# The first attention stage of a fused attention and two-FFN kernel: keys in four pieces, transposes copied by two engines, value sums placed whole

## What was changed

- The first batch's keys come in four pieces (14, 14, 12 and 8 groups of 16 keys) in place of three of 16, with the first queries ahead of the last piece. The first tile's near scores wait for the first piece and the queries, its far scores for all maxima.
- DVE, not ACT, copies the transposes of tiles 1, 3, 5 and 7. The transposes of tile 10 go to another PSUM bank and no longer wait for a copy; tile 11's wait for the copy of tile 9. TensorE's order of the last transposes and values changes. The new function `copied(s)`, not shown in the diff, gives the semaphore and count of the engine that copies tile s.
- The weights of unit 1 load behind the fifth value pair. Their sums are made by DVE right behind its mask of tile 11, not by POOL behind its normalising of tiles 8 to 10. The second batch's keys load once these weights are there, before once the fifth value pair was.
- The second batch's value sums are made like the first's (24 matmuls of 128 columns each, in place of 12 of 256), copied by ACT with four activations of a quarter row each to their own partitions, and placed by one DMA, not four, ahead of the loads of tile pair 7.
- ACT's and DVE's lists at the seam are in another order: two pieces of the second batch's key maxima go ahead of the low parts, `c11(0)` ahead of `x_sum(0, 1)`, and in phase 0 `w_lo_b` and a mask move.

The diff, cut to its core:

```diff
--- before.py
+++ after.py
@@ -32,9 +32,11 @@
+KSPLIT = (0, 14, 28, 40, 48)
+KPIECES = len(KSPLIT) - 1
...
@@ -72,6 +74,8 @@
+TRANS_DVE = (1, 3, 5, 7)
 SUMS_AT = ((0, 4), (4, 8), (8, TILES))
...
@@ -192,7 +195,9 @@
-        trans_ps = quads(X1)
...
+        def first_trans_ps(s):
+            return quads(AT1 if s == LAST_A - 2 else X1)
...
@@ -368,7 +382,7 @@
                 if b == 0:
-                    lo, hi = 16 * c + (c > 0), 16 * c + 17 + (c == 2)
+                    lo, hi = KSPLIT[c] + (c > 0), KSPLIT[c + 1] + 1 + (c == KPIECES - 1)
                     sp.dma_start(k_raw[:, lo:hi].rearrange("p n a j -> p (n a j)"),
...
@@ -394,16 +408,10 @@
                 sp.wait_ge(trans_done, LAST_A)
-                for j in range(4):
-                    late, y = divmod(j, 2)
-                    n = P - WIN - VHALF if late else VHALF
-                    row = WIN + late * VHALF
-                    part_of = v_part[BLOCK * j:BLOCK * j + n].unsqueeze(1).to_broadcast([n, 4, DM // 2])
-                    sp.dma_start(v_a[row:row + n, :, y * (DM // 2):(y + 1) * (DM // 2)], part_of).then_inc(v_late_sums, 16)
+                sp.dma_start(v_a[WIN:], v_sum[WIN:].unsqueeze(1).to_broadcast([P - WIN, 4, DM])).then_inc(v_late_sums, 16)
...
@@ -461,9 +469,10 @@
-            for c in range(3):
+            for c in range(KPIECES - 1):
                 load_k_raw(0, c)
             load_q(0)
+            load_k_raw(0, KPIECES - 1)
             load_w(0)
@@ -478,11 +487,11 @@
             load_v(3)
+            load_v(4)
             load_w(1)
-            load_v(4)
             load_v(5)
...
-            sp.wait_ge(v_first_loaded[4], 16)
+            sp.wait_ge(w_loaded[1], 32)
             for c in range(3):
@@ -495,8 +504,8 @@
             load_w(3)
+            place_late_sums()
             load_late(7)
-            place_late_sums()
             load_w(4)
@@ -528,29 +537,20 @@
-            def first_value_sums():
-                pe.wait_ge(sel_ready, 1)
+            def value_sums(b):
+                if b:
+                    pe.wait_ge(masked_ready, LAST_A - 1)
+                    pe.wait_ge(*copied(LAST_A - 1))
+                else:
...
@@ -560,15 +560,19 @@
                 if s == 0:
-                    pe.wait_ge(k_sum_ready, 3)
-                keys = k_raw[:, QT // SUB * s:QT // SUB * s + WSUBS], k_sum[:, 0]
-                for x in range(2):
-                    for k, lo, hi in ((keys[0], 0, WIN), (keys[1], WIN, COLS)):
-                        for half, row in ((0, 0), (1, 1), (1, 0), (0, 1)):
-                            a = pair_at(2 * row + x, half)
-                            rows = slice(row * D, row * D + D)
-                            last = nc.tensor.matmul(dst[half * QT:half * QT + QT, row, x * COLS + lo:x * COLS + hi],
-                                                    q[rows, r, a], k[rows, :, a], start=True, stop=True)
+                    pe.wait_ge(k_raw_loaded[0][0], 16)
+                near = k_raw[:, QT // SUB * s:QT // SUB * s + WSUBS], 0, WIN
+                far = k_sum[:, 0], WIN, COLS
...
+                order = ((0, near), (1, near), (0, far), (1, far)) if s == 0 else ((0, near), (0, far), (1, near), (1, far))
+                for i, (x, (k, lo, hi)) in enumerate(order):
+                    if s == 0 and i == 2:
+                        pe.wait_ge(k_sum_ready, KPIECES)
+                    for half, row in ((0, 0), (1, 1), (1, 0), (0, 1)):
+                        a = pair_at(2 * row + x, half)
+                        rows = slice(row * D, row * D + D)
+                        last = nc.tensor.matmul(dst[half * QT:half * QT + QT, row, x * COLS + lo:x * COLS + hi],
+                                                q[rows, r, a], k[rows, :, a], start=True, stop=True)
                 last.then_inc(scores_done, 1)
...
@@ -774,9 +778,13 @@
                     pe.wait_ge(selected, 1)
+                elif s == LAST_A - 2:
+                    pe.wait_ge(masked_ready, s + 1)
+                elif s == LAST_A - 1:
+                    pe.wait_ge(*copied(s - 2))
                 else:
-                    pe.wait_ge(prob_t_ready, s)
-                transposes(s, trans_ps)
+                    pe.wait_ge(*copied(s - 1))
+                transposes(s, first_trans_ps(s))
@@ -797,19 +805,19 @@
                 if s == 3:
-                    first_value_sums()
+                    value_sums(0)
             first_transposes(LAST_A - 3)
+            first_transposes(LAST_A - 2)
             first_values(8)
-            first_transposes(LAST_A - 2)
+            first_transposes(LAST_A - 1)
             first_values(9)
-            first_transposes(LAST_A - 1)
             first_values(10)
...
             p2(1)
-            late_value_sums()
+            value_sums(1)
@@ -863,7 +871,12 @@
                 act.wait_ge(v_sum_done, 2)
-                nc.scalar.activation(v_part[:], v_sum_ps[1][:, 0:DM // 2], ACT.Copy).then_inc(v_sum_ready, 1)
+                for done in v_first_sums:
+                    act.wait_ge(done, 16)
+                for j in range(4):
+                    last = nc.scalar.activation(v_sum[WIN:, j * QUARTER:(j + 1) * QUARTER],
+                                                v_sum_ps[1][BLOCK * j:BLOCK * j + BLOCK, 0:QUARTER], ACT.Copy)
+                last.then_inc(v_sum_ready, 1)
@@ -1039,20 +1052,20 @@
             for s in range(LAST_A):
-                if s >= 3:
-                    copy_trans(s - 3, trans_ps)
+                if s >= 3 and s - 3 not in TRANS_DVE:
+                    copy_trans(s - 3, first_trans_ps(s - 3))
                 exponentials(s)
...
                     w_hi_s(0)
+            copy_trans(LAST_A - 3, first_trans_ps(LAST_A - 3))
+            x_part_hi(0, X_B11)
+            copy_trans(LAST_A - 2, first_trans_ps(LAST_A - 2))
             first_copy_out(3)
-            copy_trans(LAST_A - 3, trans_ps)
-            x_part_hi(0, X_B11)
-            copy_trans(LAST_A - 2, trans_ps)
             x_part_hi(0, X_B21)
-            copy_trans(LAST_A - 1, trans_ps)
+            copy_trans(LAST_A - 1, first_trans_ps(LAST_A - 1))
             first_copy_out(4)
+            w_hi_a(1)
             first_copy_out(5)
-            w_hi_a(1)
             x_part_hi(0, X_B22)
...
@@ -1174,6 +1191,10 @@
+            def copy_trans(s, src):
+                dve.wait_ge(trans_done, s + 1)
+                nc.vector.tensor_copy(prob_t_of(s), src).then_inc(prob_t_dve, 1)
@@ -1215,6 +1236,8 @@
                 dve.wait_ge(x_hi_ready, x_hi_count(k, m))
+                if k == 0 and m == X_B21:
+                    dve.wait_ge(attn_done, 9)
                 nc.vector.tensor_tensor(x_lo[:, m], src, x_hi[:, m], ALU.subtract).then_inc(x_lo_ready, 1)
...
@@ -1326,26 +1349,29 @@
                 mask_scores(s)
+                if s - 3 in TRANS_DVE:
+                    copy_trans(s - 3, first_trans_ps(s - 3))
                 if s >= 1:
...
                     place_v_sum()
+            weight_sums(1)
             inverses(LAST_A - 1)
+            key_maxima(1, 0)
             x_part_lo(0, X_B11)
+            key_maxima(1, 1)
             x_part_lo(0, X_B21)
-            key_maxima(1, 0)
-            key_maxima(1, 1)
             w_lo_a(1)
-            dve.wait_ge(k_sum_ready, 5)
+            dve.wait_ge(k_sum_ready, KPIECES + 2)
             x_sum(0, 0)
+            c11(0)
             x_sum(0, 1)
-            c11(0)
+            x_sum(0, 2)
             x_part_lo(0, X_T2)
+            key_maxima(1, 2)
             x_part_lo(0, X_T1)
-            x_sum(0, 2)
-            key_maxima(1, 2)
+            x_sum(0, 3)
             x_part_lo(0, X_T3)
-            x_sum(0, 3)
             x_part_lo(0, X_B22)
@@ -1356,6 +1382,9 @@
                         c22(u - 1)
+                    if late and r == 1:
+                        w_lo_b(u)
+                        mask_scores(LAST_A)
                     if late and r >= 2:
@@ -1371,10 +1400,10 @@
                             w_lo_s(u + 1)
-                            w_lo_b(u + 1)
-                        elif r == 1:
-                            inverses(LAST_A)
-                        mask_scores(LAST_A + r)
+                        else:
+                            if r == 1:
+                                inverses(LAST_A)
+                            mask_scores(LAST_A + r)
                         if 0 < u < u1:
...
@@ -1492,15 +1519,13 @@
                 if 1 <= s <= 3:
-                    first_weight_sums(0, s - 1)
+                    first_weight_sums(s - 1)
                 elif s == 4:
...
                     first_w_lo_s()
-                elif 8 <= s <= 10:
-                    first_weight_sums(1, s - 8)
```

More of the change, by code:

```diff
@@ L34 @@
 VCH = S // P
+KSPLIT = (0, 14, 28, 40, 48)
+KPIECES = len(KSPLIT) - 1
 RING = 4
 SEL0 = WIN + (VCH - 1) * (P // BLOCK)
-VHALF = NB // 2
 MASKS = 3
@@ L161, in build @@
         v_sum = at("v_sum", 193536, [DM])
-        v_part = at("v_part", 195584, [DM // 2])
```

(59 more changed lines are left out.)

## What the kernel has to compute

```python
k_sum = k.reshape(B, H, nb, block, D).max(axis=3)
v_sum = v.reshape(B, H, nb, block, D).mean(axis=3)
scores_l_m = np.where(mask_l, scale * (q @ k.T), -1e9)            # near keys
scores_s = scale * np.einsum('bhsd,bhnd->bhsn', q, k_sum) + np.log(block)
a = softmax(concatenate([scores_l_m, scores_s], axis=-1))
x = matmul(a, concatenate([v, v_sum], axis=2))
g = x @ w_gate; x = ((g * sigmoid(g)) * (x @ w_val)) @ w_out      # layer 1
h = x @ w_in; x = where(h >= 1, h, where(h <= -1, 0, (h + 1) ** 2 / 4)) @ w_out2
```

## Where the time went without the edit

| | us |
|---|---|
| Time, median of 3 runs (lowest, highest) | 602.92 (602.81, 604.42) |
| The profiled execution, its own time | 597.77 |
| Its span | 596.0 |
| TensorE busy | 575.7 (97%) |
| DVE busy | 454.3 (76%) |
| ACT busy | 363.5 (61%) |
| POOL busy | 83.8 (14%) |

### One profiled run, no edit

The page is one execution under the profiler, slowest core; times in us unless marked ns, Lnnn a source line. Parts: engine busy times, 40 slices in busy tenths (PEclk is TensorE's granted clock), DMA queues, the critical chain, the costliest instruction groups (busy, mean ns, idle before and its releaser), DMA issues.

```text
span 596.0 us, 10664 instructions
## 1 busy us (share of the span) xinstructions
PE 575.7 (97%) x3960; PEld 538.0 (90%) x3960; DVE 454.3 (76%) x902; ACT 363.5 (61%) x734; POOL 83.8 (14%) x80
## 2 busy tenths in 40 slices
PE   3888999999999999999999999999999999999997
PEld 3766899999999999999999999998888999988886
DVE  5769788777586668888686668998998679979833
ACT  4986888889745465555545456665664456655532
POOL 3940331233300012222200000000000000000000
PEclk9999999999999999999999999999999999999999
DMA  9996634262121012223122112321211413012112
GB/s 331 229 308 184 175 116 127 78 196 71 37 71 54 35 38 75 79 76 133 62 72 60 48 36 71 124 89 53 69 57 35 149 65 123 2 50 73 56 53 107
DMA packets 31535, 57.64 MB, mean 97 GB/s; under 512 B 3196, under 2 KB 6012, under 8 KB 31484
## 3 DMA queue, kind: packets, MB, share of 16 engines
q1 hardware_dynamic: 31484, 56.96, 30.0%
HBM read 52.23 MB, written 3.15 MB: 93 GB/s over the span
## 4 chain that ended last, share of the span: by engine, by line
PE 91%; DVE 3%; ACT 3%; issue 1%; DMA 1%; POOL 0%; SPq 0%; ACTq 0%; DVEq 0%; POOLq 0%
PE ps L621 47%; PE ps L767 22%; PE ps L733 17%; PE ps L611 2%; PE ps L591 1%; ACT prob_s L883 1%; PE ps L584 1%; DMA k_raw<-k_t_dram 1%; PE ps L570 1%; DVE k_sum L1156 1%; DVE x_lo L1218 1%; DVE t_first L1211 1%; ACT x_hi L925 1%; DVE masked L1173 0%; PE ps L741 0%
## 5 line engine op out<-in xcount | busy, mean ns | idle before, releaser
L621 PE MATMUL ps<-x_hi,w_hi 128*128 128x384 f32 x560 | 190.5, 340 | 2.6 <-DVE part L1256 1.0
L621 PE MATMUL ps<-x_lo,w_hi 128*128 128x384 f32 x560 | 187.5, 335 | 0.0
L621 PE MATMUL ps<-x_hi,w_lo 128*128 128x384 f32 x560 | 187.4, 335 | 0.0
L621 PEld LDWEIGHTS ps<-x_hi,w_hi 128*128 128x128 f32 x560 | 105.1, 188 | 7.5 <-issue 3.2
L621 PEld LDWEIGHTS ps<-x_hi,w_lo 128*128 128x128 f32 x560 | 105.2, 188 | 0.1
L621 PEld LDWEIGHTS ps<-x_lo,w_hi 128*128 128x128 f32 x560 | 105.1, 188 | 0.0
L1003 ACT ACTIVATE wout_hi<-wout_raw 128x512 fp32r<-128x512 f32 x56 | 35.3, 631 | 92.4 <-PE ps L767 50.2
L767 PE MATMUL ps<-wout_hi,hid_lo 128*128 128x512 f32 x192 | 74.8, 389 | 0.0
L767 PE MATMUL ps<-wout_lo,hid_hi 128*128 128x512 f32 x192 | 74.8, 389 | 0.0
L767 PE MATMUL ps<-wout_hi,hid_hi 128*128 128x512 f32 x192 | 74.7, 389 | 0.0
L1279 DVE TENSOR_TENSOR wout_lo<-wout_raw,wout_hi 128x512 fp32r<-128x512 f32 x56 | 39.4, 703 | 40.4 <-ACT wout_hi L1003 40.2
(11 more groups left out here) (122 smaller groups left out, 898.9 us busy)
## 6 DMA issues: line engine op xcount, KB each, us to landing
w_raw<-w_dram SPq DMA_DIRECT2D x80, 256.0 KB, 3.0
wout_raw<-w_dram SPq DMA_DIRECT2D x56, 256.0 KB, 2.6
out_dram<-y_out SPq DMA_DIRECT2D x12, 256.0 KB, 2.1
v_s<-v_rows_dram SPq DMA_DIRECT2D x6, 384.0 KB, 8.9
v_a<-v_rows_dram SPq DMA_DIRECT2D x6, 384.0 KB, 3.9
v_tok_a<-v_rows_dram SPq DMA_DIRECT2D x3, 512.0 KB, 7.9
k_raw_b<-k_t_dram SPq DMA_DIRECT2D x3, 512.0 KB, 4.6
v_tok_b<-v_rows_dram SPq DMA_DIRECT2D x3, 512.0 KB, 8.2
```

The source lines that it names most:

```text
L621: last = nc.tensor.matmul(dst, lhs, rhs, start=start and kk == 0 and i == 0, stop=kk == 1 and i == 2, skip_group_check=not start)
```

## Timing with the edit

New time over old: 0.9963, so close to no change.

| | before | changed |
|---|---|---|
| Median of 22 executions each, taken side by side, us | 600.56 | 598.75 |
| Lowest and highest, us | 598.02 and 604.42 | 596.38 and 603.15 |
| Ratio, 95% interval | | 0.9963 (0.9945 to 0.9981) |

What follows compares the result with a forecast made beforehand. TensorE bounds the kernel, without gaps from 70 us on, so only earlier gaps can be won: 0.5 + 1.2 + 0.6 + 1.0 - 0.9, or 2.4 us, from 602.92 to 600.5 us, range 598.5 to 602.4.

Steps and rivals of the forecast that it cites:

- the first tile's near scores are done while the last keys land, 0.5 us: First gap, 8.6 us wait for key maxima: far scores start about as before, near scores already done; wins 0.5 us.
- two engines copy the transposes and a second bank takes the last ones, 1.2 of 2.2 us of waiting: Softmax stages: four copies moved to DVE and a second bank win 1.2 of TensorE's 2.2 us waiting for ACT's copies.
- POOL is no longer held up by the weights of unit 1, 0.6 us: Later tiles' normalising: POOL's 0.96 us wait for unit 1's weights goes, DVE has room for the sums; wins 0.6 us.
- the second batch's keys hold up the second low part, minus 0.9 us between the first two products: Seam: key maximum ahead of first low part delays the second to 41.3 us; gap of about 0.9 us between products.
- c11 ahead of the second input sum, plus 1.0 us: Seam, DVE's list: c11 moved ahead of the second input sum removes TensorE's wait of 1.0 us.
- The strongest way to the other side: Seam: weights and keys land 3 us later, first products wait for key maxima and low parts; kernel takes 604.5 us.

## Looking back

### Why the gain came out near the prediction while most of its terms did not

**The main cause.** The gain is made by the order of DVE's list at the seam between the first batch's attention and unit 0; no other part of the change is shown to add to it. With nothing but this list changed in the kernel before, the part from the first product to the end took 553.4 us instead of 555.3, and the kernel 0.9972 of its time; with nothing but this list put back in the changed kernel the ratio was 1.0000 and that part took 556.2 us. The changed kernel itself has 553.4 to 553.6 us there. It ran at 0.9963 of the time before (0.9945 to 0.9981). That the first product only came later, and so gave DVE time, does not explain it: with one entry of the old list moved the first product came 4.1 us later than before, and the part behind it still took 555.0 us.

In what follows, "full clock" is the median of those executions whose mean granted clock was 0.998 or more, and "the undisturbed profile" is a second profiled execution of the changed kernel, at a clock of 1.00 throughout.

**The size was forecast as 2.4 us and came out as 2.2.** That agreement is luck. The forecast of 600.5 us started from 602.92, the median of three executions; measured were 598.75 against 600.56. 2.3 us of the forecast sum were to come ahead of the first product, where nothing is shown to have come, and 0.1 us from the seam, where 1.7 to 1.9 us came.

**Step "the first tile's near scores are done while the last keys land, 0.5 us": failed.** The near scores did start early, at 7.64 us in the undisturbed profile against 8.58. But the queries now go ahead of the last key piece, DVE's maxima end at 9.0 us instead of 8.4, and the far scores wait for them for 0.5 us. The first mask started at 9.93 us, and at 10.07 in the other profile of the changed kernel, against 10.05 before: nothing that exceeds the difference between executions. The prediction held the end of the maxima fixed and counted only what was taken from behind it.

**Step "two engines copy the transposes and a second bank takes the last ones, 1.2 of 2.2 us of waiting": failed.** In the undisturbed profile of the changed kernel TensorE still waits for transposed tiles or their makers: 1.1 us for ACT's copy of tile 8, 0.8 us for one of DVE's, 0.2 us for another of ACT's, and 2.3 us, up from 1.4, for POOL. Before, it was 4.5 against these 4.4 us:

```profile
PE ps L591 <- ACT prob_ts L896: 2.2, 2, 1.1
PE ps L591 <- POOL prob_s L1446: 1.4, 1, 1.4
PE ps L591 <- ACT prob_tx L896: 0.9, 1, 0.9
```

What left the waits for copies came back as waits for POOL's normalising. That the chain from exponential to inverse to normalising to transposes sets the pace at the end of this stage fits these rows, but no run took it apart. With all copies back with ACT and the keys, transposes, loads and weight sums ahead of the seam as before, the kernel took 597.30 us at full clock, against 597.27.

**Step "POOL is no longer held up by the weights of unit 1, 0.6 us": failed in the same way.** POOL no longer waits 0.96 us for the weights of unit 1. It waits 0.95 us for DVE's inverses instead, near the same place.

**Step "the second batch's keys hold up the second low part, minus 0.9 us between the first two products": did not come.** It needed an early first product. That started at 41.65 us, and the second product followed without a gap, although two terms of the step were off as well: the keys were issued at 34.9 us and not at 33.3 (with the old loads in the changed kernel it was 34.5 us, so most of this is not the new order's doing), and the second low part ended at 42.6 us and not by 41.3. How a key maximum between the low parts opens such a gap was seen rightly: with three loads held back and the keys issued at 39.3 us, the second product came 0.96 us later behind the first (1.98 against 1.02 us).

**Step "c11 ahead of the second input sum, plus 1.0 us": failed, and it is the step that matters most.** (`c11` is an addition that DVE makes and that a later product waits for.) The wait for c11 did go, as forecast. But with c11 moved alone the part from the first product on got shorter by 0.3 us at most; the wait for the low parts grew from 0.6 to 1.9 us. The prediction credited one entry with the gain, and the list as a whole made it: 1.7 to 1.9 us. TensorE's waits for its products, 38 to 75 us, in the kernel before:

```profile
PE ps L621 <- DVE part L1256: 1.0, 1, 1.0
PE ps L621 <- DVE x_lo L1218: 0.6, 1, 0.6
PE ps L621 <- DVE part L1262: 0.4, 1, 0.4
PE ps L621 <- ACT part L964: 0.3, 1, 0.3
PE ps L621 <- DVE w_lo L1237: 0.3, 1, 0.3
PE ps L584 <- DMA k_a<-k_sum: 0.2, 1, 0.2
```

The five for products are 2.6 us; in the undisturbed profile of the changed kernel they are 1.5 us (1.0 for low parts, 0.5 for ACT), and the 0.2 us for a load of the block keys is gone too. The other 0.4 to 0.6 us lie in gaps that these rows do not name. Two of the waits that went belong to moves that the prediction gave no term: the 0.4 us for `c22` (L1262), which now stands ahead of a mask and of a low part of the weights, and the 0.3 us for `w_lo`, ahead of which one key maximum has moved away, to before the first low part. The third and fourth input sums and the last key maximum go one or two places up. Which move counts for how much was not tried one by one.

**The strongest way to the other side**, first products waiting for late keys, was seen only with the fifth and sixth value pairs and the weights of unit 1 held back until the values of tile 4 were done. The keys were issued 6.0 us later than before there, and the kernel took 600.33 us, not 604.5; the prediction does not say from which rows it has 604.5.

**What stays open.** Whether the front, that is all of the change ahead of the seam, is worth anything. At full clock it is not seen (597.30 us from six executions without it, 597.27 from nine with it). Over all executions the median with the front put back was 1.0 us higher, six of its twelve executions had a lowered clock, and of the changed kernel beside it three of twelve. But when the changed kernel was first measured it was 13 of 22, so these counts settle nothing.

### What to carry to other kernels

Where one engine's list feeds the bound engine through a seam, look at the list as a whole: which entry is needed by which product, and in which order. One entry moved alone can hand its wait to the next, as c11 did here. Before crediting a removed wait, ask what stands right behind it; here a copy's wait gave way to that of the engine ahead of the copy. And cut the span at an instruction that both kernels have: a rest that repeats within 0.2 us shows an effect of 1.9 us that total times, scattered over 6 us, only just resolve. Check then that a later cut does not itself shorten the rest.

### What the runs showed of the hardware

TensorE has holes at a fixed place in its instruction stream. In seven of the eight profiled executions it stopped between the same two matmuls of tile 4's values (its record 961 of weight loads and matmuls), for 0.4 to 3.75 us, with no wait in the program there; in the eighth (DVE's list put back) it passed there without a stop and was idle for 1.69 us ahead of record 1217, which is 256 records later; 0.87 us of these lie behind the weight load, and the profile names nothing that ended them. In all seven an instruction transfer of 16 KB had begun 2.5 to 2.8 us before it went on, in the eighth 2.7 us before record 1217 and 3.05 us before record 961, where it did not stop. The Trainium skill, "Runtime: NRT & Kernel Launch", section "Instruction fetch mechanics", says that instructions are refilled in blocks of 16 KiB, 256 instructions, and calls the cost of crossing such a boundary mostly hidden. The spacing of 256 and the 16,384 bytes agree with it. If the holes are such crossings, "hidden" does not hold here, with up to 3.75 us. The other hole of the first profile of the changed kernel, 1.95 us at record 652, is not at such a distance and stays unexplained.

The part of DMA traffic of one such moment, 26 to 30 us of the undisturbed profile of the changed kernel (the first line is the share of the 16 engines in tenths):

```profile
DMA  8979999999979997999899899799999997999999
...
q1 hardware_dynamic: 575, 1.08, 100.8%
q8 instruction: 1, 0.02, 1.9%
```

The transfer of instructions shares the engines with loads that fill them. From record 961 to the start of the next instruction transfer 1.3 us passed where they were 14% and 27% busy (in the first profile of the changed kernel and with loads held back), and 1.6 to 4.2 us in the six other executions. That the fetch starts late behind bulk loads, and so makes the long holes, fits this, but was only argued: the one experiment on it did not empty the engines in time. In that experiment the engines were empty from 30 to 32 us, and TensorE still went on only 2.64 us after the transfer had begun; so what differs between the long and the short holes is when the transfer begins, and not how long TensorE waits behind its start.

Near the end of the longest hole, 3.75 us, the granted clock went to its lower level, 1.2 GHz, for 6.8 us, and four transposes took 1.7 times as long. At the end of the hole of 1.98 us it fell as well, for 3.4 us; around that of 2.25 us, in the kernel with the new list alone, and that of 1.80 us, with c11 moved alone, it stayed at 1.00. In the latter kernel it fell 9 us later, at 40.8 us and for 3.4 us, when TensorE had just waited 1.31 us for POOL and 0.66 us for ACT. So an idle stretch can cost more than its own length, its length alone does not say whether it will, and ordinary waits can do it as well as holes.
